# Two-layer FFN on one core: banks emptied by the other engine at layer changes, plain low parts at the end, tables loaded ahead, weight pieces moved

### What does this kernel compute?

```python
w = softmax(weight, axis=-1)                     # 8 heads x 7 taps, 24 channels a head
x = sum(w[head, k] * x_padded[:, s + k] for k in range(7))
h = x @ moe_w_in;   x = (h * sigmoid(h)) @ moe_w_out        # layer one, SiLU
h = x @ moe2_w_in;  out = where(h > 0, h, exp(min(h, 0)) - 1) @ moe2_w_out   # layer two, ELU
```

### What was edited?

- `emptier(s)` names the engine that copies bank x of stage s: it goes by the layer of the next stage, and no longer by the layer of the stage itself. Engine 0 is ScalarE, 1 is VectorE. It differs at the seven layer changes.
- The last four units, and not only the last, use the plain low parts: ten products and no `gsum`.
- The activation table of the next layer is loaded by a one-element activation at the end of the last unit before a layer change.
- The weight pieces of layer two go to the periods 8, 9, 14, 15, 24, 25, 28 and 30; those of layer two stand behind the period's other work, those of layer one before it. The last two differences of GpSimd follow at once.
- The taps and conversions of chunk 1 move to later periods.
- The hidden banks from unit 3 on swap their places, and units 3 and 4 wait for the activation of units 1 and 2.

```diff
--- before.py
+++ after.py
@@ -65,19 +65,19 @@
     def tap_period(c, grp, k):
         i = grp * NTAP + k
         if c == 1:
-            return [1, 1, 2, 2, 3, 3, 3, 3, 4, 4, 4, 5, 5, 5][i]
+            return [1, 1, 2, 2, 3, 3, 4, 4, 5, 5, 5, 5, 5, 5][i]
         if c % GROUP == 0:
             return NPAIR * (stage_of(c, 0) - GROUP + i // 4) + (0, 1, 6, 7)[i % 4]
         return NPAIR * (stage_of(c, 0) - 1) + [-2, -1, -1, 0, 0, 1, 1, 3, 4, 4, 4, 5, 5, 5][i]
 
     def hi_a_period(c):
         if c == 1:
-            return 4
+            return 5
         return NPAIR * stage_of(c, 0) - (17 if c % GROUP == 0 else 6)
 
     def low_a_period(c):
         if c == 1:
-            return 4
+            return 6
         return NPAIR * stage_of(c, 0) - (12 if c % GROUP == 0 else 5)
 
     def hi_b_period(c, half):
@@ -94,7 +94,7 @@
     def by_scalar(c, grp):
         return c == 1 and grp == 1 or c % GROUP != 0 and c > 1
 
-    SPLIT2 = [9, 11, 13, 14, 22, 30, 32, 34]
+    SPLIT2 = [8, 9, 14, 15, 24, 25, 28, 30]
 
     def piece_period(q):
         if q >= NPAIR:
@@ -106,7 +106,7 @@
 
 
     def summed(v):
-        return PLAIN <= v < NUNIT - 1
+        return PLAIN <= v < NUNIT - LAG
 
     def sums_before(v, l):
         return sum(1 for i in range(v) if summed(i) and layer(i // NPAIR) == l)
@@ -155,11 +155,14 @@
         mix0 = ring[:, 1, 0:HT]
 
 
+        def home(u):
+            return u % 2 if u < 2 else (u + 1) % 2
+
         def hidden(u):
-            return ring[:, 2:4, :].rearrange("p t n -> p (t n)") if u == 2 else hid[u % 2][:, :]
+            return ring[:, 2:4, :].rearrange("p t n -> p (t n)") if u == 2 else hid[home(u)][:, :]
 
         def hidden_part(u, t):
-            return ring[:, 2 + t, :] if u == 2 else hid[u % 2][:, t * TOK:(t + 1) * TOK]
+            return ring[:, 2 + t, :] if u == 2 else hid[home(u)][:, t * TOK:(t + 1) * TOK]
 
 
 
@@ -307,8 +310,12 @@
             l, j = divmod(q, NPAIR)
             return [w_out_1, w_out_2][l][j * PW:(j + 1) * PW, :].rearrange("(t p) d -> p t d", p=P)
 
+
+        def emptier(s):
+            return 1 if s == NSTAGE - 1 else layer(s + 1)
+
         def from_x_before(s):
-            return 2 * (second_layer_before(s) if layer(s) else first_layer_before(s))
+            return 2 * sum(1 for i in range(s) if emptier(i) == emptier(s))
 
         block = ctx.enter_context(nc.Block())
 
@@ -387,14 +394,12 @@
                 eng.tensor_tensor(gsum[:, u % NG, :], glo[:, u % NG, 0:TOK].bitcast(F32),
                                   glo[:, u % NG, TOK:2 * TOK].bitcast(F32), ALU.add).then_inc(s_gsum[1], 1)
 
-            for l, half in ((0, 0), (0, 1), (1, 0)):
-                differences(l, half)
+            for l in range(2):
+                for half in range(2):
+                    differences(l, half)
             for u in range(NUNIT):
                 if layer(u // NPAIR) and summed(u):
                     gate_sum(u)
-                if u == GROUP * NPAIR + 2:
-                    differences(1, 1)
-
 
         @block.scalar
         def _(eng):
@@ -446,7 +451,6 @@
                     eng.wait_ge(s_x2lo, 2 * first_layer_before(s))
                 if second_layer_before(s):
                     eng.wait_ge(s_store, 32 * second_layer_before(s))
-
 
             def from_x(s):
                 main_free(s)
@@ -518,7 +522,7 @@
             def empty(u):
                 for s in range(NSTAGE - 1):
                     if evac_period(s, 0) == u:
-                        if layer(s) == 0:
+                        if emptier(s) == 0:
                             from_x(s)
                         from_y(s)
 
@@ -532,9 +536,9 @@
                     if u >= 2:
                         eng.wait_ge(s_glo, last_in_gate(u) + 1)
                     if layer(u // NPAIR) and urank(u) == NG:
-                        eng.wait_ge(s_wim, NPIECE - 2)
-                        eng.wait_ge(s_wir, 2 * (NPIECE - 2))
-                        eng.wait_ge(s_wol, 2 * (NPIECE - 2))
+                        eng.wait_ge(s_wim, NPIECE)
+                        eng.wait_ge(s_wir, 2 * NPIECE)
+                        eng.wait_ge(s_wol, 2 * NPIECE)
                     if u == 0:
                         eng.activation(g[:, 0, 0:TOK], hidden_part(0, 0), ACT.Silu).then_inc(s_fn0, 1)
                         eng.activation(g[:, 0, TOK:2 * TOK], hidden_part(0, 1), ACT.Silu).then_inc(s_fn, 1)
@@ -551,14 +555,9 @@
                     if after_next(u):
                         gate_hi(u - 1)
 
-                for q in range(NSTG + 1, NPIECE):
-                    if piece_period(q) == u:
+                for q in range(3, NPAIR):
+                    if (0 if q == 3 else piece_period(q)) == u:
                         hi_in(q)
-                for q in range(1, NPIECE):
-                    if q == 3 and u == 0 or q == NSTG and piece_period(q) == u:
-                        hi_in(q)
-                    if out_period(q) == u:
-                        hi_out(q)
                 for s in range(NSTAGE):
                     if layer(s) == 0 and evac_period(s, 1) == u:
                         x2_hi_a(s)
@@ -573,6 +572,15 @@
                     for part in range(4):
                         if hi_b_period(c, part // 2) == u:
                             conv_hi_b(c, part)
+                for q in range(1, NPIECE):
+                    if q >= NPAIR and piece_period(q) == u:
+                        hi_in(q)
+                    if out_period(q) == u:
+                        hi_out(q)
+
+                if 0 < u < NUNIT - 1 and layer(u // NPAIR) != layer((u + 1) // NPAIR):
+                    eng.activation(tstat[:, 6:7], tstat[:, 7:8], ACT.Silu if layer(u // NPAIR) else ACT.Exp)\
+                       .then_inc(s_tab, 1)
                 if 0 < u < NUNIT and layer(u // NPAIR) == 0:
                     round_gate(u)
 
@@ -712,7 +720,7 @@
             def elu(u):
                 e = gate(u)
                 eng.wait_ge(s_fn, u + 1)
-                eng.scalar_tensor_tensor(e, e, -1.0, hid[u % 2][:, :], ALU.add, ALU.max).then_inc(s_elu, 1)
+                eng.scalar_tensor_tensor(e, e, -1.0, hidden(u), ALU.add, ALU.max).then_inc(s_elu, 1)
 
             def end_elu():
                 for t in range(2):
@@ -755,7 +763,7 @@
             def sum_tail(s):
                 tail_free(s)
                 eng.wait_ge(s_y, NPAIR * (s + 1))
-                eng.wait_ge(s_fromx[layer(s)], from_x_before(s) + 1)
+                eng.wait_ge(s_fromx[emptier(s)], from_x_before(s) + 1)
                 if layer(s) == 0:
                     eng.tensor_tensor(as_made(tail[LOW, :]), by_sixteen(bank_y(s)[HIGH, :]),
                                       by_sixteen(tail[HIGH, :]), ALU.add).then_inc(s_tail, 1)
@@ -765,14 +773,14 @@
             def take_tail(u):
                 for s in range(NSTAGE - 1):
                     if evac_period(s, 0) == u:
-                        if layer(s):
+                        if emptier(s):
                             from_x(s)
                         sum_tail(s)
 
             def sum_main(s):
                 eng.wait_ge(s_mm2, NPAIR * (s + 1))
                 eng.wait_ge(s_fromy, s + 1)
-                eng.wait_ge(s_fromx[layer(s)], from_x_before(s) + 2)
+                eng.wait_ge(s_fromx[emptier(s)], from_x_before(s) + 2)
                 eng.tensor_tensor(main[:, :], bank_z(s), main[:, :], ALU.add).then_inc(s_main, 1)
 
             def x2_low_a(s):
@@ -802,12 +810,10 @@
                         gate_low(u - 1)
                 elif u == 0:
                     first_gate()
-                for q in range(1, NPIECE):
-                    if q == 3 and u == 0 or q >= NSTG and piece_period(q) == u:
+                for q in range(3, NPAIR):
+                    if (0 if q == 3 else piece_period(q)) == u:
                         low_in_main(q)
                         low_in_rest(q)
-                    if out_period(q) == u:
-                        low_out(q)
                 for s in range(NSTAGE):
                     if s < NSTAGE - 1 and evac_period(s, 0) == u:
                         sum_main(s)
@@ -824,6 +830,12 @@
                         conv_low_a(c)
                     if low_b_period(c) == u:
                         conv_low_b(c)
+                for q in range(1, NPIECE):
+                    if q >= NPAIR and piece_period(q) == u:
+                        low_in_main(q)
+                        low_in_rest(q)
+                    if out_period(q) == u:
+                        low_out(q)
                 if 0 < u < NUNIT and layer(u // NPAIR) == 0:
                     gate_low(u)
                     if summed(u):
@@ -836,7 +848,9 @@
         @block.tensor
         def _(eng):
             def hidden_free(u):
-                if u >= 2:
+                if u in (3, 4):
+                    eng.wait_ge(s_fn, u - 2)
+                elif u >= 2:
                     if layer((u - 2) // NPAIR):
```

(24 more changed lines are left out.)

### What did one profiled run look like?

How to read it: one execution, slowest core, us unless ns; L and a number is a source line. 1 busy time by engine, 2 the same in 40 slices (tenths; PEclk the granted TensorE clock), 3 DMA queues, 4 the chain that set the end, 5 groups by cost and what they waited for, 6 DMA issues and landing times.

```text
span 1042.4 us, 22418 instructions
## 1 busy us (share of the span) xinstructions
PE 1022.5 (98%) x9252; PEld 949.7 (91%) x9252; DVE 804.6 (77%) x960; ACT 803.7 (77%) x925; POOL 193.7 (19%) x142
## 2 busy tenths in 40 slices
PE   9999999999999999999999999999999999999998
PEld 7899999888899998888889999888888999988886
DVE  8998678777978866867887976687789887667766
ACT  8787778878668767887867776878786776787885
POOL 0100014333200001433310000243331000033332
PEclk9999999999999999999999999999999999999999
DMA  6330000001000000000100000000011000000000
GB/s 183 92 87 14 5 1 2 17 16 32 16 17 17 17 1 1 4 14 16 32 16 17 17 17 1 1 16 1 17 32 31 2 1 2 2 1 16 17 6 26
DMA packets 19956, 21.45 MB, mean 21 GB/s; under 512 B 4496, under 2 KB 14736, under 8 KB 19856
## 3 DMA queue, kind: packets, MB, share of 16 engines
q1 hardware_dynamic: 19552, 19.64, 7.1%
q10 hardware_dynamic: 304, 0.40, 0.1%
HBM read 13.74 MB, written 6.29 MB: 19 GB/s over the span
## 4 chain that ended last, share of the span: by engine, by line
PE 84%; DVE 7%; issue 4%; ACT 3%; SPq 1%; DMA 1%; DVEq 0%; ACTq 0%
PE hid L900 42%; PE ring L933 42%; DVE glo L702 2%; DVE g L715 1%; DVE mixa L602 1%; ACT g L549 1%; ACT g L547 1%; DVE main L753 0%; DVE tail L752 0%; DMA stg<-w_in 0%; DVE wi L641 0%; DVE stg L715 0%; ACT stg L547 0%; SPq L334 0%; ACT tail L455 0%
## 5 line engine op out<-in xcount | busy, mean ns | idle before, releaser
L900 PE MATMUL hid<-xs,wi 64*128 64x512 f32 x4335 | 869.1, 378 | 7.3 <-DVE g L715 3.0
L933 PE MATMUL ring<-ghi,wo 64*128 64x512 f32 x3054 | 766.0, 378 | 7.3 <-DVE main L753 6.2
L900 PEld LDWEIGHTS hid<-xs,wi 64*128 64x128 f32 x4335 | 695.7, 187 | 43.4 <-issue 5.9
L933 PEld LDWEIGHTS ring<-ghi,wo 64*128 64x128 f32 x3054 | 486.1, 186 | 30.5 <-DVE main L753 7.4
L933 PE MATMUL ring<-glo,wo 64*128 64x512 f32 x1084 | 396.4, 377 | 0.0
L387 POOL TENSOR_TENSOR gsum<-glo 128x512 fp32r<-128x512 f32 x127 | 184.3, 1451 | 774.5 <-DVE glo L702 774.5
L702 DVE TENSOR_TENSOR glo<-g,ghi 128x1024 fp32r<-128x1024 f32 x214 | 261.9, 1224 | 76.1 <-ACT ghi L516 75.9
L933 PEld LDWEIGHTS ring<-glo,wo 64*128 64x128 f32 x1084 | 201.6, 186 | 6.8 <-DVE glo L730 0.4
L542 ACT ACTIVATE g<-hid 128x1024 f32<-128x1024 f32 x126 | 128.7, 1022 | 76.9 <-PE hid L900 74.3
L933 PE MATMUL ring<-gsum,wo 64*128 64x512 f32 x476 | 179.7, 378 | 0.0
L516 ACT ACTIVATE ghi<-g 128x1024 fp32r<-128x1024 f32 x127 | 133.6, 1052 | 55.2 <-PE ring L933 54.4
(11 more groups left out here) (78 smaller groups left out, 556.2 us busy)
## 6 DMA issues: line engine op xcount, KB each, us to landing
stg<-w_in SPq DMA_DIRECT2D x16, 256.0 KB, 3.4
outT<-main SPq DMA_DIRECT2D x16, 256.0 KB, 2.0
xa<-x_rows SPq DMA_DIRECT2D x15, 259.0 KB, 3.1
outT<-tail SPq DMA_DIRECT2D x16, 128.0 KB, 2.3
xb<-x_rows SPq DMA_DIRECT2D x30, 65.5 KB, 2.9
stg<-w_out SPq DMA_DIRECT2D x16, 96.0 KB, 2.5
stg<-w_out SPq DMA_DIRECT2D x16, 64.0 KB, 2.3
stg<-w_out SPq DMA_DIRECT2D x16, 32.0 KB, 2.4
```

Of the source, the lines that this page charges most:

```text
L900: return eng.matmul(hidden_part(u, t), wt, in_turn(mv), start=start, stop=stop)
L933: return eng.matmul(to, wo[layer(s)][rows, j, k:k + P], in_turn(tile[rows, v % NG, t * TOK:(t + 1) * TOK]), start=rows != LOW and j == 0 a ...
```

### How long did it take before?

| | before |
|---|---|
| median of 3 runs | 1042.84 us (1042.36 to 1046.69) |
| profiled execution, its own time | 1044.74 us |
| profiled execution, span | 1042.4 us |
| TensorE matmul busy | 1022.5 us, 98% |
| VectorE busy | 804.6 us, 77% |
| ScalarE busy | 803.7 us, 77% |
| GpSimd busy | 193.7 us, 19% |
| mean granted TensorE clock | 0.996 |

### What did the forecast say?

TensorE, busy for 1022.5 of 1042.4 us, was taken as the bound. Terms 9 + 3.8 + 1 - 0.3 = 13.5 us less, taken as 12.5, gave 1030.3 us, range 1026 to 1036.5.

### Did it help?

The edit saved 1.2% of the run time.

The changed kernel takes 1031.68 us (median of 4 runs, 1031.47 to 1031.95); the kernel before, run beside it, takes 1044.76 us (4 runs, 1042.36 to 1047.10). The ratio is 0.9875, with a 95% interval of 0.9846 to 0.9904: between 10 and 16 us less. The profiled execution took 1031.88 us, with a span of 1030.1 us where before it was 1042.4.

The account below looks back on a forecast made before the run.

Parts of the forecast that it names:

- Layer two to layer one: Three changes where TensorE waits 2.1 us for VectorE's copy at line 753; copies on ScalarE give 3 us each, 9 us.
- Layer one to layer two: Four changes; table load of 1.28 us and later weight pieces leave the way: 2 us at first, 0.6 at others, 3.8 us.
- The start: Two TensorE waits of 0.7 us, for lines 542 and 626, should go: 1 us in all, VectorE doing the same work.
- The end: Three plain units cost three more matmul slots of 0.21 us, partly paid by a shorter VectorE operation: 0.3 us more.
- The way to no gain: Crowded units 5 to 9 make TensorE wait a unit, new copies wait too: 10 us back, 1041 us, 1044 with dip.
- waits that would only move: Allowance over the whole kernel for waits that move instead of going: the summed 13.5 us gain is taken as 12.5.

### Why was the prediction right?

The forecast was 1030.3 us, in a range of 1026 to 1036.5, and the kernel took 1031.68. The main cause is the one that it named: at the three changes from layer two to layer one, TensorE waited 2.1 us each time for VectorE's two copies out of the first bank, which stood at the end of a full queue. With nothing but the choice of the emptying engine changed, the kernel before fell from 1044.64 to 1035.04 us, and the changed kernel with that choice put back rose by 7.05 us to 1038.73. With nothing but the table loads moved, the kernel before took 1041.74 us and kept its three waits of 2.1 to 2.2 us. The terms below are read from the start of each unit's activation in the two profiled executions.

- Layer two to layer one, forecast 9 us: measured 7.6. The forecast priced each change at 3 us, from one stretch that lost 2 us to standing still and the rest to a granted clock of 0.95. That price is right for a change with the lower clock behind it, 3.1 us, but in the profile before only two of three had it; the third gave 1.4. And the 2.1 us wait did not go to nothing: 0.8 us are left, now for VectorE's sum, which the forecast hadn't looked at.
- Layer one to layer two, forecast 3.8 us: measured 4.6. The first gave 2.24, forecast 2; moving the weight pieces alone gave 1.60 there. The others gave 0.58, 0.59 and 1.16, forecast 0.6 each. The size was right and the reason half wrong: the forecast put these gains down to the table loads ahead. Without those loads the changed kernel takes 1031.98 us, 0.3 more, since the moved copies alone, put into the kernel before, give 0.57, 0.59 and 0.65. The loads ahead alone give 0.50 to 0.58 at each of the four. Either part gets the half microsecond; only at the fourth change do the two add up.
- The start, forecast 1 us: nothing (+0.02 us up to unit 32) in the profile of the changed kernel, and 0.42 to 0.45 us sooner in three other kernels with the same start, in whose profiles a weight piece landed 0.4 to 0.5 us sooner. The step that failed was that two waits of 0.7 us, for ScalarE's activation and for VectorE's low part of the input, should go and their time with them. They did go, and the wait for a weight's low part fell from 1.5 to 0.9 us, but TensorE then stood 1.3 us on issue, 0.8 us for the sum into `tail` at the first stage's end and 0.2 to 0.7 us for an output weight. VectorE had as much to do, in another order.
- The end, forecast 0.3 us more: 0.07 us less. With the sums put back into the last units the end took those 0.07 us longer, though it has three matmul slots fewer: VectorE's operation beside GpSimd's sum takes 1.50 us, without it 0.42.
- The way to no gain was an overload of VectorE in units 5 to 9 that would cost 10 us. The forecast read VectorE's load between 44 and 75 us, which is units 8 to 14; units 5 to 9 run from 30 to about 52 us. Between 30 and 55 us VectorE was busy for 23.6 of 25 us, 23.2 before, and TensorE got through 218 matmuls, 212 before. Units 13 to 15 do start 1.0 us later than before; by unit 17 that is made up.
- The median of before moved from 1042.84 to 1044.76 us as runs were added. The forecast of 12.5 us less was counted from the first; measured side by side it is 13.1, and between the spans of the two profiles 12.3.
- The total is closer than its terms. The start and the changes from layer two to layer one gave less than forecast, the changes from layer one to layer two and the end more, and 1 us was taken off for waits that would only move, without naming them. That the total came so near is in part luck.

### What carries over to other kernels?

When one job can be done by two engines, give it by the load of the period in which it is done, not by the stage to which the data belongs; at a change of phase the two differ. Don't add up two remedies that shorten the same chain: try each with the other in place, since after the first another engine may be the last. A wait of TensorE can be worth more than its length, so look at the granted clock behind it before pricing it.

### What did the runs show of the hardware?

The clock behind a wait of TensorE was not the same every time. In the four profiles with a wait of 2.1 to 2.2 us at each change from layer two to layer one (the kernel before, the tables alone, the weight pieces alone, the changed kernel with the copies given back) 7 of 12 waits were followed by 3 to 4 us at the lower clock (1.2 GHz, granted clock 0.50), each costing 1.7 us; which ones differed from profile to profile. In the four profiles with waits of 0.8 to 0.9 us (the changed kernel, the banks alone, the tables taken out, the sums put back) none of 12 was. This goes with the spread of the times: those of the kernel before lay between 1042.33 and 1047.57 us, those of the changed kernel between 1031.47 and 1031.95. That the dips make this spread isn't shown, as only one execution of each kernel has a trace. What decides about a single dip stays open.
